# Where the low parts of q and k are split and dealt, and where the weights stand in the DMA queue, in a fused attention and MoE kernel

## The chip, the cores and the metric

The kernel runs on one core of a Trainium2 chip. The metric is the device time of one launch in microseconds (us). All times here are of that core. TensorE is called PE, VectorE DVE, ScalarE ACT, GpSimd POOL, and SyncE, which only issues DMAs here, SP.

## The reference

Three layers follow one another. Attention has 4 x 8 = 32 heads of 576 tokens and head dimension 64; a score is kept where it is within tau = 0.02 of the row's maximum:

```python
scores = scale * np.matmul(q, k.transpose(0, 1, 3, 2))
thresh = np.max(scores, axis=-1, keepdims=True) - tau
scores = np.where(scores >= thresh, scores, -1000000000.0)
attn = np.exp(scores - np.max(scores, axis=-1, keepdims=True))
attn = attn / (np.sum(attn, axis=-1, keepdims=True) + 1e-09)
x = np.matmul(attn, v)                       # 32 heads; then 2304 tokens x 512
x = ((x @ w_a) * (x @ w_b)) @ w_out          # 512 -> 1536 -> 512
h = x @ w_in                                 # 512 -> 1024; then h * softmax(h),
out = layer_norm(h * softmax(h)) * g @ w_out2   # a layer norm with gain, 1024 -> 512
```

All of it is float32.

## The kernel before, in words

Each float32 operand of a matmul is split in two float32r parts: a high part (a copy to float32r, on ACT) and a low part (the operand less its high part, a subtraction on DVE or POOL). Products are summed from high x high, high x low and low x high.

**Attention** takes the first third of the time, one head after another; every engine has a function `step(i, j)` for head h = 4i + j (`ROLL` = 4), and the lists of the engines meet only through semaphores. A head has `NT` = 5 tiles ("slots", t = 0 to 4) of 128 queries or keys, the last of 64. In the slot t of head h, PE does, in this order:

- `scores` (L1002, L1003), four matmuls for a query tile of a later head: slot 0 takes tile 4 of head h + 1, and slots 1 to 4 take tiles 0 to 3 of head h + 2 (`early_tile`). They use one pair of PSUM banks, so they wait until DVE has reduced the tile before (`max_done`).
- `scores_t` (L1017, L1018), four matmuls for key tile t of head h, with the row's maximum already subtracted by two extra rows of the operand `qx`. In slot 0 they wait for those rows (`max_in`), and in slot t for the mask of tile t - 2 (`mask_done`).
- `values` (L1038), the product of probabilities and v, six or four matmuls; those of a head run on into the first three slots of the next.

That makes 20 + 20 + 28 = 68 matmuls for a head, each with 288 columns.

DVE's step has in each slot `score_max` (L763, the negated maximum of the scores tile) and then `mask` (L778, for the tile of the slot before). In slot 2 it also has `turn_max` (L771) between the two, which turns the maxima of head h + 1 to rows, and after the mask `low_qk` (L753) for head h + 3 (`AHEAD` = 3): 128 x 576 elements, q in the lower and k in the upper 64 partitions. ACT's step has `exps` (L548), `high_probs` (L556), `copy_head` (L563), `high_max` (L569), `high_v` (L541), and in slot 0 `high_qk` (L535) for head h + 3. POOL's step has `low_probs` (L479) for five tiles, `low_max` (L487) and `split_v` (L464).

**SP's queue.** The step for head h issues, strictly in order, each with its wait before it: `deal_high` of head h + 3 (L295, L296, L297 and L299; it waits for `qk_hi_done`), `store_max` of head h + 1 (L311, waits for `turn_max`), `deal_low` of head h + 3 (L305, L306, waits for `qk_lo_done`), `load_max` of head h + 1 (L316, waits until the store has landed in DRAM), `load_qk` of head h + 5 (L282), `load_v` (L287), `move_head` (L323), and `spread_sums` or `store_inverse` (L329, L334). Dealing copies the parts of q and k to the places in `ops` from which PE reads them. The buffers `qk_raw`, `qk_hi` and `qk_lo` have two places each. The maxima make the way from DVE over DRAM into the rows of `qx`:

```python
def store_max(i, j):
    sp.wait_ge(max_turned, h + 1)
    sp.dma_start(max_dram[h]..., max_turn[:, :]).then_inc(max_out[r], 16)
def load_max(i, j):
    sp.wait_ge(max_out[r], ...)
    sp.dma_start(ops[D:D + 2, 1, r, :]..., max_dram[h]...).then_inc(max_in[r], 16)
```

Ahead of its step for head 28, SP also issues `load_inverse(0, ...)` (L343, four DMAs) and `load_w(0)` (L401, three DMAs of 256 KB). The first are for the normalisation of the first chunk of tokens at the end of DVE's head 29; the others are the first block of `w_a`, `w_b` and `w_out`, which ACT splits at the ends of heads 30 and 31.

The **MoE** stage (L1055 to L1057 and L1117 to L1119) and the **last stage** (L1150 to L1178) follow. The diff does not touch them.

Of the kernel before, what the change touches and what calls it, by code (L numbers as in the profile page):

```python
# [16 lines left out]
F32 = mybir.dt.float32  # L17
F32R = mybir.dt.float32r
ALU = mybir.AluOpType
# [16 lines left out]
def build_program(nc, qkT, v_tiles, tau, w_a, w_b, w_o, w_in, w_out, g_col, eye, out):  # L36
    heads, D, S = qkT.shape[0], qkT.shape[1] // 2, qkT.shape[2]
# [4 lines left out]
    HALF = S // 2  # L42
# [13 lines left out]
    AHEAD = 3  # L56
    DEALT = 6 * 16
    ROLL = 4
# [9 lines left out]
    with outer:  # L68
# [16 lines left out]
        with ExitStack() as a:  # L85
            qk_raw = sb(a, "qk_raw", [P, 2, S])
# [191 lines left out]
        def _(sp):  # L278
            def load_qk(i, j):
                h = i * ROLL + j  # L280
                at_least(sp, qk_lo_done, h - 1)
                sp.dma_start(qk_raw[:, j % 2, :], qkT[h]).then_inc(qk_in[j % 2], 16)  # L282
# [3 lines left out]
                at_least(sp, v_lo_set, h - 1)  # L286
                sp.dma_start(v_raw[:, j % 2, :, :], v_tiles[h].rearrange("p (t d) -> p t d", d=D)).then_inc(v_in[j % 2], 16)  # L287

            def deal_high(i, j):
                h, r = i * ROLL + j, j % ROLL  # L290


                sp.wait_ge(qk_hi_done, h + 1)
                hi, o = qk_hi[:, j % 2, :].bitcast(F32), ops[:, :, r, :].bitcast(F32)
                sp.dma_start(o[0:D, 0, :], hi[0:D, :]).then_inc(ops_in[r], 16)  # L295
                sp.dma_start(o[D:P, 0, :], hi[0:D, :]).then_inc(ops_in[r], 16)  # L296
                sp.dma_start(o[0:D, 2:4, :], hi[D:P, :].rearrange("p (o s) -> p o s", o=1).to_broadcast([D, 2, S]))\  # L297
                  .then_inc(ops_in[r], 16)
                sp.dma_start(o[D:D + 2, 1, :], zeros[:, :]).then_inc(ops_in[r], 16)  # L299

            def deal_low(i, j):
                h, r = i * ROLL + j, j % ROLL
                lo, o = qk_lo[:, j % 2, :].bitcast(F32), ops[:, :, r, :].bitcast(F32)
                sp.wait_ge(qk_lo_done, h + 1)
                sp.dma_start(o[0:D, 1, :], lo[0:D, :]).then_inc(ops_in[r], 16)  # L305
                sp.dma_start(o[D:P, 2, :], lo[D:P, :]).then_inc(ops_in[r], 16)  # L306

# [44 lines left out]
            def step(i, j, deals=True, loads=True, more=True):  # L352
                first = isinstance(i, int) and i * ROLL + j == 0
                if deals:
                    deal_high(i, j + AHEAD)
                if more:
                    store_max(i, j + 1)
                if deals:
                    deal_low(i, j + AHEAD)
                if more:  # L360
                    load_max(i, j + 1)
                if loads:
                    load_qk(i, j + AHEAD + 2)
                if more and not (isinstance(i, int) and i * ROLL + j + 2 >= heads):
                    load_v(i, j + 2)
                if not first:
                    move_head(i, j - 1)
                if j % 2 == 0:
                    for_pair(spread_sums, i, j // 2 - 1)
                else:  # L370
                    for_pair(store_inverse, i, j // 2 - 1)
# [4 lines left out]
            sp.dma_start(tau_in[:, :], tau.to_broadcast([P, 1])).then_inc(consts_in, 16)  # L376
            sp.dma_start(gain[:, :], g_col).then_inc(consts_in, 16)
            sp.wait_ge(consts_set, CONSTS)
            deal_high(0, 1)
            deal_low(0, 1)  # L380
            load_qk(0, 2)
            load_v(0, 0)
# [1 line left out]
            load_qk(0, 3)  # L384
            load_max(0, 0)
            load_v(0, 1)
            deal_high(0, 2)
            deal_low(0, 2)
            load_qk(0, 4)
            for i in range(2):  # L390
# [12 lines left out]
            for i in (heads // ROLL - 2, heads // ROLL - 1):  # L403
                for j in range(ROLL):
                    h = i * ROLL + j
                    if h == PAIR * (LAST_PAIR_OF_CHUNK_0 + 2):

                        for r in range(2):
                            sp.wait_ge(inverse_out[r], 16 * (LAST_PAIR_OF_CHUNK_0 // 2 + (1 if r == 0 else 0)))
                        load_inverse(0, inverse_first)  # L410
                        load_w(0)
                    step(i, j, deals=(h + AHEAD < heads), loads=(h + AHEAD + 2 < heads), more=(h + 1 < heads))

            last = heads // ROLL - 1
            load_w(1)
# [114 lines left out]
        def _(act):  # L530
# [62 lines left out]
            def step(i, j):  # L593
                final = isinstance(i, int) and i == last
                for t in range(NT):
                    exps(i, j, t)
                    if t == 2 and not (isinstance(i, int) and i * ROLL + j == 0):
                        copy_head(i, j - 1)
                    if t >= 1:
                        high_probs(i, j, t - 1)  # L600
                    elif not (isinstance(i, int) and i * ROLL + j == 0):
                        high_probs(*((i, j - 1) if j else (i - 1, ROLL - 1)), NT - 1)
                    if t == 0 and not (final and j + 1 >= ROLL):
                        high_max(i, j + 1)
                    if t == 0 and not (final and j + AHEAD >= ROLL):
                        high_qk(i, j + AHEAD)
                    if t == NT - 1 and not (final and j + 1 >= ROLL):
                        high_v(i, j + 1)
                    if final:
                        early(j, t)  # L610
# [9 lines left out]
            high_qk(0, 2)  # L620
            act.wait_ge(consts_set, CONSTS)
            high_v(0, 0)

            last = heads // ROLL - 1
            for i in range(2):
# [119 lines left out]
        def _(dve):  # L745
# [1 line left out]
            dve.memset(max_cols[:, :].bitcast(F32), 0.0).then_inc(ones_set, 1)  # L747
            dve.memset(neg_max[:, :, :], 0.0).then_inc(ones_set, 1)

            def low_qk(i, j):  # L750
                h = i * ROLL + j
                dve.wait_ge(qk_hi_done, h + 1)
                dve.tensor_tensor(qk_lo[:, j % 2, :], qk_raw[:, j % 2, :], qk_hi[:, j % 2, :].bitcast(F32),  # L753
                                  ALU.subtract).then_inc(qk_lo_done, 1)

            def score_max(i, j, t, ps=s_ps):
                h = i * ROLL + j
# [55 lines left out]
            def step(i, j):  # L813
                final = isinstance(i, int) and i == last
                for t in range(NT):
                    ei, ej, et = early_tile(i, j, t)
                    if not (final and ej >= ROLL):
                        score_max(ei, ej, et)
                    if t == 2 and not (final and j + 1 >= ROLL):
                        turn_max(i, j + 1)  # L820
                    if t >= 1:
                        mask(i, j, t - 1)
                    elif not (isinstance(i, int) and i * ROLL + j == 0):
                        mask(i, j - 1, NT - 1)
                    if t == 2 and not (final and j + AHEAD >= ROLL):
                        low_qk(i, j + AHEAD)
                    if t == 3 and j % 2 == 1:
                        for_pair(invert, i, j // 2 - 1)
                    if final and (j, t) == (1, NT - 1):

                        for r in range(ROLL):
                            dve.wait_ge(head_moved[r], 16 * (heads // ROLL - 1))
                        normalize(0, inverse_first)
                    if final and j == 2 and 1 <= t <= NK:
                        low_x(0, (t - 1,))
                    if final and j == 3 and t < 2:
                        low_w(0, (t,))
# [414 lines left out]
```

## Time and profile before

| | us |
|---|---|
| median of 3 runs (1034.27 to 1036.06) | 1034.49 |
| the profiled execution: its own time | 1037.56 |
| its span | 1035.7 |
| attention, from start to the last mask of head 31 | 362.2 |
| PE busy | 984.2 (95%) |
| DVE / ACT / POOL busy | 570.5 / 435.8 / 276.1 |

The span is what the trace covers; the execution's own time is 1.9 us more. The profiled execution took 3.07 us more than the median of the three others. A matmul's busy time overlaps its neighbour's, so that a PE shown as busy does not tell how fast it goes; the distance of starts does. In the rows below "<-" after an idle time names what ended it.

### The profile page before, as it was taken

The page shows a single profiled execution, that of the slowest core. Times are in us where ns is not written, and L with a number is a line of the kernel's source. Part 1 is how long each engine was busy: PE and PEld are TensorE (multiplying, and loading weights), DVE is VectorE, ACT ScalarE, POOL GpSimd, SP SyncE. Part 2 cuts the span into 40 slices and gives each one's busy share as a digit, 9 for nine tenths or more (in the row PEclk, how much of TensorE's full clock was granted, in tenths as well). Part 3 has the DMA queues.
Part 4 walks back from the last instruction along what each step waited for, and adds up shares of the span by engine and source line. Part 5 has one row for each costly group of instructions (what it writes and reads, how often), then busy time and mean ns, then how long its engine had stood idle before and what let it go on. Part 6 is the DMA issues. An engine that isn't in the chain of part 4 may idle for free.

```text
span 1035.7 us, 16686 instructions
## 1 busy us (share of the span) xinstructions
PE 984.2 (95%) x5776; PEld 923.9 (89%) x5776; DVE 570.5 (55%) x909; ACT 435.8 (42%) x771; POOL 276.1 (27%) x252
## 2 busy tenths in 40 slices
PE   5999999999997899999999999999999999999998
PEld 4888888888887799999999999999999878888886
DVE  5888888888886864412221221321213576665564
ACT  2777778787775753311211211211213332222321
POOL 1778787777775710000000000000000000000000
PEclk9999999999998899999999999999999999999999
DMA  6566665666564154301001000000010200000000
GB/s 155 126 152 146 149 146 149 147 147 149 145 150 124 30 159 131 94 17 32 0 0 30 0 6 24 0 0 0 0 65 16 82 21 20 20 20 20 29 22 31
DMA packets 51580, 71.34 MB, mean 69 GB/s; under 512 B 14558, under 2 KB 24926, under 8 KB 51548
## 3 DMA queue, kind: packets, MB, share of 16 engines
q1 hardware_dynamic: 51548, 70.95, 26.2%
q8 instruction: 16, 0.26, 0.1%
q14 instruction: 16, 0.13, 0.0%
HBM read 33.25 MB, written 5.32 MB: 37 GB/s over the span
## 4 chain that ended last, share of the span: by engine, by line
PE 82%; DVE 8%; issue 6%; DMA 1%; SPq 1%; POOL 1%; ACT 0%; DVEq 0%; POOLq 0%; ACTq 0%
PE PS L1055 10%; PE PS L1057 10%; PE PS L1056 10%; PE PS L1038 7%; PE PS L1117 5%; PE PS L1119 5%; PE PS L1118 5%; PE PS L1002 4%; PE PS L1003 3%; PE PS L1017 3%; PE PS L1176 3%; PE PS L1178 3%; PE PS L1177 3%; PE PS L1152 3%; PE PS L1150 3%
## 5 line engine op out<-in xcount | busy, mean ns | idle before, releaser
L479 POOL TENSOR_TENSOR p_lo<-prob,p_hi 128x576 fp32r<-128x576 f32 x128 | 186.8, 1461 | 54.9 <-ACT p_hi L556 54.4
L1055 PE MATMUL PS<-x_hi,w_ab_rolled 128*128 128x384 f32 x576 | 192.4, 334 | 0.0
L1056 PE MATMUL PS<-x_lo,w_ab_rolled 128*128 128x384 f32 x576 | 192.4, 334 | 0.0
L1057 PE MATMUL PS<-x_hi,w_ab_rolled 128*128 128x384 f32 x576 | 192.4, 334 | 0.0
L873 DVE TENSOR_TENSOR gate<-gate,PS 128x384 f32<-128x384 f32 x72 | 39.9, 554 | 254.6 <-ACT gate L644 254.6
L763 DVE TENSOR_REDUCE neg_max<-PS 128x1 f32<-128x576 f32 (+1 forms) x160 | 120.0, 750 | 56.1 <-PE PS L1003 56.0
L644 ACT ACTIVATE gate<-PS 128x384 f32<-128x384 f32 x72 | 35.4, 492 | 270.1 <-PE PS L1057 270.1
L556 ACT ACTIVATE p_hi<-prob 128x576 fp32r<-128x576 f32 (+1 forms) x160 | 109.2, 683 | 55.3 <-DVE prob L778 54.4
L1002 PE MATMUL PS<-ops 128*128 128x288 f32 (+1 forms) x320 | 98.2, 321 | 34.3 <-DVE neg_max L763 25.7
L778 DVE SCALAR_TENSOR_TENSOR prob<-PS,neg_tau,prob 128x576 f32<-128x576 f32 (+1 forms) x160 | 127.7, 799 | 0.7 <-ACT prob L548 0.7
L516 POOL MEMSET halfpow<- 128x1 f32 x1 | 0.1, 99 | 447.1 <-PE PS L1119 447.1
L548 ACT ACTIVATE prob<-PS 128x576 f32<-128x576 f32 (+1 forms) x160 | 103.2, 645 | 31.3 <-PE PS L1018 26.8
L1057 PEld LDWEIGHTS PS<-x_hi,w_ab_rolled 128*128 128x128 f32 x576 | 108.1, 188 | 0.0
L1055 PEld LDWEIGHTS PS<-x_hi,w_ab_rolled 128*128 128x128 f32 x576 | 108.1, 188 | 0.0
L1056 PEld LDWEIGHTS PS<-x_lo,w_ab_rolled 128*128 128x128 f32 x576 | 108.1, 188 | 0.0
L1017 PE MATMUL PS<-ops 128*128 128x288 f32 (+1 forms) x320 | 97.6, 319 | 9.0 <-DMA ops<-max_dram 4.8
L1002 PEld LDWEIGHTS PS<-ops 128*128 128x128 f32 (+1 forms) x320 | 60.0, 187 | 45.6 <-DVE neg_max L763 36.2
L1117 PE MATMUL PS<-g_hi,w_od 128*128 128x384 f32 x288 | 96.2, 334 | 0.0
L1118 PE MATMUL PS<-g_lo,w_od 128*128 128x384 f32 x288 | 96.2, 334 | 0.0
L1119 PE MATMUL PS<-g_hi,w_od 128*128 128x384 f32 x288 | 96.2, 334 | 0.0
L1003 PE MATMUL PS<-ops 128*128 128x288 f32 (+1 forms) x320 | 93.9, 307 | 0.0
L1018 PE MATMUL PS<-ops 128*128 128x288 f32 (+1 forms) x320 | 91.8, 301 | 0.0
(90 smaller groups left out, 1813.5 us busy)
## 6 DMA issues: line engine op xcount, KB each, us to landing
qk_raw<-qkT_dram SPq DMA_DIRECT2D x32, 288.0 KB, 2.9
ops<-qk_hi SPq DMA_DIRECT2D x62, 144.0 KB
ops<-qk_hi SPq DMA_DIRECT2D x31, 288.0 KB
ops<-qk_lo SPq DMA_DIRECT2D x62, 144.0 KB
v_raw<-v_tiles_dram SPq DMA_DIRECT2D x32, 160.0 KB, 2.9
xT<-head_sb SPq DMA_DIRECT2D x32, 144.0 KB, 3.0
out_dram<-o_sb SPq DMA_DIRECT2D x18, 256.0 KB, 2.0
stage<-inverse_dram SPq DMA_DIRECT2D x20, 192.0 KB, 3.9
```

Source lines behind the costliest of these rows:

```text
L479: pool.tensor_tensor(dst, prob[0:n, r, :], p_hi[0:n, r, :].bitcast(F32), ALU.subtract).then_inc(p_lo_done, 1)
L763: dve.tensor_reduce(out=neg_max[0:n, j % 2, t:t + 1], in_=ps[0:n, :, 0:HALF], axis=AX_XY, op=ALU.max, negate=True).then_inc(max_done, 1)
L778: dve.scalar_tensor_tensor(out=e, in0=ps[0:n, :, 0:HALF], scalar=neg_tau[0:n, 0:1], in1=e, op0=ALU.is_ge, op1=ALU.mult).then_inc(mask_done, 1)
L1002: pe.matmul(ps[0:n, b, 0:HALF], qq[:, r, queries], kk[:, r, cols], start=True, stop=False)
L1003: ins = pe.matmul(ps[0:n, b, 0:HALF], qx[:, r, queries], kx[:, r, cols], start=False, stop=True)
L1017: pe.matmul(ps[0:n, b, 0:HALF], kk[:, r, keys], qq[:, r, cols], start=True, stop=False)
L1055: pe.matmul(bank, w[:, 0, :], x_hi[:, k, :], start=(k == 0), stop=False)
L1056: pe.matmul(bank, w[:, 0, :], x_lo[:, k, :], start=False, stop=False)
L1057: ins = pe.matmul(bank, w[:, 1, :], x_hi[:, k, :], start=False, stop=(k == NK - 1))
L1117: pe.matmul(bank, w[:, 0, :], g_hi[:, f % 2, :], start=(f == 0), stop=False)
L1118: pe.matmul(bank, w[:, 0, :], g_lo[:, f % 2, :], start=False, stop=False)
L1119: ins = pe.matmul(bank, w[:, 1, :], g_hi[:, f % 2, :], start=False, stop=(f == NF - 1))
```

## The change

It makes four edits.

- DVE: `low_qk` of head h + 3 is made in two halves of 288 columns each, one as the last thing of slot 0 and one as the last of slot 1, in place of one instruction in slot 2. Only the second half raises `qk_lo_done`.
- ACT: `high_qk` moves from slot 0, where it was for head h + 3, to slot 3, for head h + 4. `high_qk(0, 3)` is added ahead of the first step.
- SP: in each step both deals now come first, ahead of `store_max`, and the first of them waits for `qk_lo_done` in place of `qk_hi_done`; `load_qk` goes ahead of `load_max`.
- SP, near the end: the loads of `inverse_first` go behind the step of head 28; `w_a`'s first block goes behind the step of head 29, and those of `w_b` and `w_out` behind the step of head 30.

```diff
--- before.py
+++ after.py
@@ -286,11 +286,11 @@
                 at_least(sp, v_lo_set, h - 1)
                 sp.dma_start(v_raw[:, j % 2, :, :], v_tiles[h].rearrange("p (t d) -> p t d", d=D)).then_inc(v_in[j % 2], 16)
 
-            def deal_high(i, j):
+            def deal_high(i, j, split=qk_lo_done):
                 h, r = i * ROLL + j, j % ROLL
 
 
-                sp.wait_ge(qk_hi_done, h + 1)
+                sp.wait_ge(split, h + 1)
                 hi, o = qk_hi[:, j % 2, :].bitcast(F32), ops[:, :, r, :].bitcast(F32)
                 sp.dma_start(o[0:D, 0, :], hi[0:D, :]).then_inc(ops_in[r], 16)
                 sp.dma_start(o[D:P, 0, :], hi[0:D, :]).then_inc(ops_in[r], 16)
@@ -301,7 +301,8 @@
             def deal_low(i, j):
                 h, r = i * ROLL + j, j % ROLL
                 lo, o = qk_lo[:, j % 2, :].bitcast(F32), ops[:, :, r, :].bitcast(F32)
-                sp.wait_ge(qk_lo_done, h + 1)
+                if isinstance(h, int) and h < ROLL:
+                    sp.wait_ge(qk_lo_done, h + 1)
                 sp.dma_start(o[0:D, 1, :], lo[0:D, :]).then_inc(ops_in[r], 16)
                 sp.dma_start(o[D:P, 2, :], lo[D:P, :]).then_inc(ops_in[r], 16)
 
@@ -353,14 +354,13 @@
                 first = isinstance(i, int) and i * ROLL + j == 0
                 if deals:
                     deal_high(i, j + AHEAD)
+                    deal_low(i, j + AHEAD)
                 if more:
                     store_max(i, j + 1)
-                if deals:
-                    deal_low(i, j + AHEAD)
+                if loads:
+                    load_qk(i, j + AHEAD + 2)
                 if more:
                     load_max(i, j + 1)
-                if loads:
-                    load_qk(i, j + AHEAD + 2)
                 if more and not (isinstance(i, int) and i * ROLL + j + 2 >= heads):
                     load_v(i, j + 2)
                 if not first:
@@ -376,7 +376,7 @@
             sp.dma_start(tau_in[:, :], tau.to_broadcast([P, 1])).then_inc(consts_in, 16)
             sp.dma_start(gain[:, :], g_col).then_inc(consts_in, 16)
             sp.wait_ge(consts_set, CONSTS)
-            deal_high(0, 1)
+            deal_high(0, 1, qk_hi_done)
             deal_low(0, 1)
             load_qk(0, 2)
             load_v(0, 0)
@@ -384,7 +384,7 @@
             load_qk(0, 3)
             load_max(0, 0)
             load_v(0, 1)
-            deal_high(0, 2)
+            deal_high(0, 2, qk_hi_done)
             deal_low(0, 2)
             load_qk(0, 4)
             for i in range(2):
@@ -403,13 +403,16 @@
             for i in (heads // ROLL - 2, heads // ROLL - 1):
                 for j in range(ROLL):
                     h = i * ROLL + j
+                    step(i, j, deals=(h + AHEAD < heads), loads=(h + AHEAD + 2 < heads), more=(h + 1 < heads))
                     if h == PAIR * (LAST_PAIR_OF_CHUNK_0 + 2):
 
                         for r in range(2):
                             sp.wait_ge(inverse_out[r], 16 * (LAST_PAIR_OF_CHUNK_0 // 2 + (1 if r == 0 else 0)))
                         load_inverse(0, inverse_first)
-                        load_w(0)
-                    step(i, j, deals=(h + AHEAD < heads), loads=(h + AHEAD + 2 < heads), more=(h + 1 < heads))
+                    if h == heads - 3:
+                        load_w(0, (0,))
+                    if h == heads - 2:
+                        load_w(0, (1, 2))
 
             last = heads // ROLL - 1
             load_w(1)
@@ -602,8 +605,8 @@
                         high_probs(*((i, j - 1) if j else (i - 1, ROLL - 1)), NT - 1)
                     if t == 0 and not (final and j + 1 >= ROLL):
                         high_max(i, j + 1)
-                    if t == 0 and not (final and j + AHEAD >= ROLL):
-                        high_qk(i, j + AHEAD)
+                    if t == 3 and not (final and j + AHEAD + 1 >= ROLL):
+                        high_qk(i, j + AHEAD + 1)
                     if t == NT - 1 and not (final and j + 1 >= ROLL):
                         high_v(i, j + 1)
                     if final:
@@ -620,6 +623,7 @@
             high_qk(0, 2)
             act.wait_ge(consts_set, CONSTS)
             high_v(0, 0)
+            high_qk(0, 3)
 
             last = heads // ROLL - 1
             for i in range(2):
@@ -747,11 +751,14 @@
             dve.memset(max_cols[:, :].bitcast(F32), 0.0).then_inc(ones_set, 1)
             dve.memset(neg_max[:, :, :], 0.0).then_inc(ones_set, 1)
 
-            def low_qk(i, j):
-                h = i * ROLL + j
-                dve.wait_ge(qk_hi_done, h + 1)
-                dve.tensor_tensor(qk_lo[:, j % 2, :], qk_raw[:, j % 2, :], qk_hi[:, j % 2, :].bitcast(F32),
-                                  ALU.subtract).then_inc(qk_lo_done, 1)
+            def low_qk(i, j, cols=slice(0, S)):
+                h = i * ROLL + j
+                if cols.start == 0:
+                    dve.wait_ge(qk_hi_done, h + 1)
+                ins = dve.tensor_tensor(qk_lo[:, j % 2, cols], qk_raw[:, j % 2, cols],
+                                        qk_hi[:, j % 2, cols].bitcast(F32), ALU.subtract)
+                if cols.stop == S:
+                    ins.then_inc(qk_lo_done, 1)
 
             def score_max(i, j, t, ps=s_ps):
                 h = i * ROLL + j
@@ -822,8 +829,8 @@
                         mask(i, j, t - 1)
                     elif not (isinstance(i, int) and i * ROLL + j == 0):
                         mask(i, j - 1, NT - 1)
-                    if t == 2 and not (final and j + AHEAD >= ROLL):
-                        low_qk(i, j + AHEAD)
+                    if t < 2 and not (final and j + AHEAD >= ROLL):
+                        low_qk(i, j + AHEAD, slice(t * HALF, (t + 1) * HALF))
                     if t == 3 and j % 2 == 1:
                         for_pair(invert, i, j // 2 - 1)
                     if final and (j, t) == (1, NT - 1):
```

## Rows read from the trace of the kernel before

**Rows 1.** The page, part 1: busy us (share of the span) and instructions.
```profile
PE 984.2 (95%) x5776; PEld 923.9 (89%) x5776; DVE 570.5 (55%) x909; ACT 435.8 (42%) x771; POOL 276.1 (27%) x252
```

**Rows 2.** Waits, 100 to 300 us: waiter <- releaser: us in total, times, longest.
```profile
PE PS L1002 <- DVE neg_max L763: 16.1, 20, 0.9
...
SPq L295 <- ACT qk_hi L535: 43.5, 19, 2.7
```

**Rows 3.** Timeline, PE, one head: start us, us, instruction [idle before].
```profile
198.33 0.35 PE L1017 MATMUL PS<-ops 128*128 128x288 f32 x1
...
205.99 0.40 PE L1002 MATMUL PS<-ops 128*128 128x288 f32 x1 [0.74 <-DVE neg_max L763]
...
208.62 0.34 PE L1017 MATMUL PS<-ops 128*128 128x288 f32 x1
```

**Rows 4.** Timeline, DVE, the same head.
```profile
200.44 0.76 DVE L763 TENSOR_REDUCE neg_max<-PS 128x1 f32<-128x576 f32 x1 [0.44 <-PE PS L1003]
201.11 0.81 DVE L778 SCALAR_TENSOR_TENSOR prob<-PS,neg_tau,prob 128x576 f32<-128x576 f32 x1
...
203.78 1.49 DVE L753 TENSOR_TENSOR qk_lo<-qk_raw,qk_hi 128x576 fp32r<-128x576 f32 x1
205.20 0.74 DVE L763 TENSOR_REDUCE neg_max<-PS 128x1 f32<-128x576 f32 x1
```

**Rows 5.** Timeline, POOL, the same head; then L753 over the run, ns min/median/max.
```profile
200.80 1.44 POOL L479 TENSOR_TENSOR p_hi<-prob,p_hi 64x576 fp32r<-64x576 f32 x1 [0.46 <-ACT p_hi L556]
...
203.23 1.43 POOL L479 TENSOR_TENSOR p_lo<-prob,p_hi 128x576 fp32r<-128x576 f32 x1
...
L753 DVE TENSOR_TENSOR qk_lo<-qk_raw,qk_hi x31: 750/1536/1673, 7.0 to 317.2; 128x576 fp32r<-128x576 f32 x31
```

**Rows 6.** Timeline, the DMA queue of SP, the same head.
```profile
201.42 0.47 SPq L295 DMA_DIRECT2D ops<-qk_hi  x1
...
204.18 0.63 SPq L311 DMA_DIRECT2D max_dram<-max_turn  x1
205.30 0.51 SPq L305 DMA_DIRECT2D ops<-qk_lo  x1
...
206.56 0.37 SPq L316 DMA_DIRECT2D ops<-max_dram  x1
```

**Rows 7.** Timeline, DVE: the transposes of the maxima of heads 2 and 29.
```profile
37.45 0.20 DVE L771 STREAM_TRANSPOSE max_turn<-max_cols 128x32 f32<-128x32 f32 x1
...
316.43 0.20 DVE L771 STREAM_TRANSPOSE max_turn<-max_cols 128x32 f32<-128x32 f32 x1
```

**Rows 8.** Timeline, SP's queue: steps 28 and 29.
```profile
313.29 2.67 SPq L343 DMA_DIRECT2D inverse_first<-inverse_dram  x4
...
325.83 0.27 SPq L316 DMA_DIRECT2D ops<-max_dram  x1
...
334.39 0.61 SPq L311 DMA_DIRECT2D max_dram<-max_turn  x1
336.42 0.26 SPq L316 DMA_DIRECT2D ops<-max_dram  x1
```

**Rows 9.** Timeline, PE: heads 28 and 29, and a later stall.
```profile
311.86 0.29 PE L1017 MATMUL PS<-ops 128*128 128x288 f32 x1
...
327.25 0.61 PE L1017 MATMUL PS<-ops 128*128 128x288 f32 x1 [4.83 <-DMA ops<-max_dram]
...
343.71 0.61 PE L1017 MATMUL PS<-ops 128*128 128x288 f32 x1 [2.84 <-DVE prob L778]
```

**Rows 10.** Windows: us, PE, PEld, DVE, ACT, POOL busy (x), PEclk, DMA share, GB/s.
```profile
198.38:204.93 6.55, 6.55 (x50) 6.50 (x50) 5.60 (x8) 5.78 (x12) 5.52 (x6) 1.00 0.61 162
...
325.40:332.20 6.80, 4.95 (x20) 4.86 (x21) 1.12 (x2) 1.54 (x4) 2.12 (x3) 0.50 0.17 49
342.50:349.30 6.80, 5.59 (x23) 5.44 (x24) 6.17 (x8) 3.87 (x8) 3.88 (x4) 0.50 0.02 2
```

## The prediction, made before the changed kernel ran

> **What bounds the kernel now.** I read the page first: PE is busy 95% of the span [rows 1], so only what PE waits for can be won. The list of waits from 100 to 300 us names one such wait of weight: `scores` waits for `score_max`, 20 times, 16.1 us [rows 2], about 0.8 us a head. The timeline of one head shows its place. Call T the start of `scores_t` in slot 0. T is 198.33 in this head and 208.62 in the next [rows 3], a period of 10.29; over the 27 periods from head 2 to head 29 the transposes give (316.43 - 37.45)/27 = 10.33 [rows 7]. Fifty matmuls follow one another without a gap in 6.55 us [rows 10], 0.131 each, so 68 need 8.9 to 9.0 us. The rest, 1.3 us, is mostly the pause before 205.99 [rows 3]. DVE explains it: `low_qk` takes 203.78 to 205.27, so `score_max` of slot 3 starts only at 205.20 [rows 4]. `low_qk` itself takes 0.75 alone and 1.54 in the median [rows 5]. In this head POOL's instruction ran from 203.23 to 204.66, and `low_qk` ended 0.61 after that [rows 4, 5]: DVE waited for POOL.
>
> The second thing to see is the way of the maxima. SP issues `store_max` at 204.18 and `load_max` at 206.56 [rows 6], and PE starts `scores_t` of the next head at 208.62, 2.06 later. The bare way, with the queue otherwise idle, is 336.42 - 334.39 = 2.03 from store to load [rows 8] and 327.25 - 325.83 = 1.42 from load to PE [rows 8, 9]. So this way is already near its limit: what removes the pause on DVE makes PE ask for the maxima 1 us earlier, and the change doesn't store them earlier but later.
>
> **The change part by part.**
>
> *Lows in halves.* Removed from slot 2: one instruction of 1.49 and the pause of about 1.1 us. Added: two halves. The 0.61 after POOL's end is the stream of 576 elements, so 0.31 for 288; alone, 0.75 - 0.61 = 0.14 more, 0.45. In slot 1 the half follows the mask, which ends at 201.92 [rows 4]. POOL runs from 200.80 to 202.24 [rows 5], so the half ends at 202.55, T + 4.2; with POOL idle it would be 201.84 + 0.45, T + 3.96. I take T + 4.1. The half of slot 0 lies in an idle stretch of DVE before 200.44 [rows 4]; if that cover goes, `score_max` of slot 1 slips by some 0.2, which PE doesn't need yet.
>
> A rule weighs against halves. The Trainium skill ("VectorE: DVE Perf Modes", section on the TRN2 errata) says that instructions reading SBUF pay a fixed time each and should have 512 elements or more. By its figure of 58 cycles + 288 at 0.96 GHz a half would be 0.36 us alone, an estimate from that page, and the sum below 0.09 less a head; no run here shows a half.
>
> *High parts a head ahead.* One copy of the same size moves from slot 0 to slot 3 of ACT, and one is added before step 0, while PE waits for the first maxima anyway. Nothing: ACT is busy 5.60 of 6.55 us [rows 10] and only the mask side waits behind it. It makes the halves free of `qk_hi_done`. Its own wait, for the deals of head h + 2, is for DMAs of the step before. If that cover goes, `exps` slip, and the mask after them.
>
> *Both deals ahead of the store.* This carries the sum. Before, `deal_high` starts at 201.42, before the lows exist (SP waited for the highs, 43.5 us over 19 heads [rows 2]), and the store only stands behind four DMAs. After, all six DMAs wait for the second half, and the store stands behind all six. Their cost on SP: 204.18 - 201.42 = 2.76 for the highs and 206.56 - 205.30 = 1.26 for the lows, up to the next issue [rows 6]; together 4.02, of which a few tenths are the gaps that end them. I take 3.9 (bounds 3.6 and 4.1).
>
> *The loop this closes.* The second half follows mask 0, mask 0 follows `exps` 0, and that follows `scores_t` 0, which is T. So each T sets the next one:
> - T to the end of the second half: 4.1 (3.96 to 4.2);
> - six deals: 0.05 + 3.9 (3.65 to 4.1);
> - store to load: 2.03 bare, at most 206.56 - 204.18 = 2.38 [rows 6]; I take 2.05, as DMAs of the lows travel before it;
> - load to PE: 1.42 bare, 2.06 in the loaded head; I take 1.9, nearest to the loaded head, since `load_qk` (288 KB) now goes just ahead of it.
>
> The sum is 12.0 us (11.0 to 12.8), against 10.33 now: 1.67 more a head, though PE has 9.0 us of work. PE would stand some 3.0 us in one piece before each T. `load_qk` ahead of `load_max` costs nothing itself: its issue lies in the wait for the store.
>
> *What the pause does to the clock.* Two stretches of the attention show a granted clock of 0.50, the 1.2 GHz level: 325.4 to 332.2 and 342.5 to 349.3 [rows 10]. They go with PE's pauses of 4.83 and 2.84 us [rows 9]. The usual pauses of about 1 us never lower it. At the low level a matmul takes 5.59/23 = 0.243 [rows 10] in place of 0.131. Fourteen of them stand between T and the scores that slot 1's `score_max` needs, so the loop grows by up to 14 x 0.11 = 1.5 us. A pause of 3.0 is near the 2.84 that lowered the clock. But a head at the low clock takes up to 3 us more for its own matmuls and so leaves a pause of only about 1.5, between the two sizes seen. I take it that every second head is slow, with 1.2 more: 0.6 a head on average, a period of 12.6.
>
> *Weights behind the maxima.* Before, seven DMAs from 313.29 on stand ahead of step 28, and `load_max` comes at 325.83 [rows 8]: T of head 28 to T of head 29 takes 327.25 - 311.86 = 15.39 [rows 9]. After, this period is an ordinary one, 12.6: -2.8. Later loads of weights: `w_b` would be issued some 3 us before ACT wants it; nothing, and if late, ACT's heads 30 and 31 slip by at most 2 us. The clock's loss after head 29 I leave, since an ordinary pause of the new kind stands there too.
>
> **The sum.** Steps 0 to 27 give 28 periods: 28 x (12.6 - 10.33) = +63.6. With -2.8 for step 28 that is +60.8. On the profiled execution's own 1037.56 this makes 1098.4; it stands 3.07 above the median, so against the median 1034.49 I forecast 1095.3.
>
> **The rivals.**
> - *The same loop, clock untouched.* Period 12.0: 28 x 1.67 - 3.4 = +43.4, 1078. For it: a pause of 3.0 may fall so that nothing is lowered. Against: 2.84 did it once.
> - *The same loop, clock lowered in every head.* Period 13.5: 28 x 3.17 - 1.9 = +86.9, 1121. This is a mechanism of this kernel if even a 1.5 us pause lowers the clock; the two sizes seen leave that open. (The Trainium skill, "TensorE: Matmul & The Clock Gate", section on HAM oscillation, tells of kernels that wait for a DMA in every tile and restart each tile at the low clock; by that rule the 1121 would hold.) No steady stretch here shows it.
> - *A shorter loop.* All terms near their lower bounds, 11.2: 28 x 0.87 - 4.2 = +20.2, 1055.
> - *Faster.* The maxima are in time, and the pause of `score_max` goes: the period falls to 9.3, and T to T of step 28 too. 28 x (-1.03) - 6.1 = -34.9, 1000. It needs the store issued by T + 9.3 - 3.95 = T + 5.35, where the deals end only at T + 8.05. It decides if all six deals are issued in 1.2 us; 2.76 and 1.26 in [rows 6] speak against that.
> - *The change doesn't do what it says.* If the high part a head ahead is held by its buffers, the half of slot 0 waits and the old pattern stays, within 0.2% of now, the least that a measurement of this kernel tells from no change.
>
> **How the numbers follow.** Every second head slow 0.43; clock untouched 0.24; every head slow 0.14; the shorter loop 0.12; faster 0.05; no change 0.02. The likeliest gives 1095. The range runs from the shorter loop to the loop that is slow in every head, 1056 to 1122, which leaves out some of their outer halves and the last two. Faster 0.05, same 0.02, slower 0.93.
>
> **What would show it.** In the profile after: PE's idle time before L1017 put down to the DMA of `max_dram`, about 3 us in nearly each head, and the wait before L1002 gone; SP's `store_max` about 3.9 us behind the first deal; transposes 12 to 13 us apart; stretches of clock 0.5 all through attention, and the MoE stages as long as before. It is wrong if transposes are under 10.3 apart, or if `store_max` isn't issued behind L306, or if the wait stands elsewhere.

## The result and the profile after

The changed kernel takes 1112.20 us (median of 4, 1109.77 to 1119.37), the kernel before 1035.28 beside it: the ratio is 1.074, with a 95% interval of 1.071 to 1.078. The forecast was slower, 1095, with a range of 1056 to 1122. The profiled execution took 1110.94 us of its own, 73.4 more than the 1037.56 of before.

The page first, parts 1, 2 and 4 (busy time, granted clock in 40 slices, chain that ended last):

```profile
PE 1015.8 (92%) x5776; PEld 953.1 (86%) x5776; DVE 577.0 (52%) x938; ACT 431.7 (39%) x771; POOL 273.0 (25%) x252
...
PEclk8898888889898888999999999999999999999999
...
PE 68%; DMA 10%; SPq 10%; DVE 6%; issue 5%; POOL 1%; ACT 0%; DVEq 0%; POOLq 0%; ACTq 0%
```

The chain of the kernel before:

```profile
PE 82%; DVE 8%; issue 6%; DMA 1%; SPq 1%; POOL 1%; ACT 0%; DVEq 0%; POOLq 0%; ACTq 0%
```

PE is busy for longer, 1015.8 against 984.2 [rows 1], though it executes the same 5776 matmuls: a first sign of a lower clock. The clock's tenths show it, 8 in most slices of the attention, which ends at 435.6 us. The chain now runs for a tenth each through DMA and SP's queue, where it had 1% of either.

The lines of the program have moved by 7 or less: `scores` is L1009 here, `scores_t` L1024, `score_max` L770, `mask` L785, `turn_max` L778 and the halves L758; on SP the deals are L295 to L299, L306 and L307, `store_max` L312 and `load_max` L317. In the experiments some lines move by a few more.

The list of waits, 100 to 300 us (waiter <- releaser: us in total, times, longest):

```profile
PE PS L1024 <- DMA ops<-max_dram: 33.1, 15, 3.3
...
PE PS L1009 <- DVE neg_max L770: 1.8, 7, 0.3
```

It answers to [rows 2]: the wait of `scores` for `score_max` fell from 16.1 us to 1.8, and a wait of `scores_t` for the maxima took its place, 15 times for 33.1 us, 2.2 each. Now one head in SP's timeline, against [rows 6]:

```profile
209.81 0.48 SPq L295 DMA_DIRECT2D ops<-qk_hi  x1
...
213.07 0.60 SPq L307 DMA_DIRECT2D ops<-qk_lo  x1
213.86 0.65 SPq L312 DMA_DIRECT2D max_dram<-max_turn  x1
...
215.94 0.27 SPq L317 DMA_DIRECT2D ops<-max_dram  x1
```

PE's timeline, the starts T of three heads, against [rows 3]:

```profile
205.79 0.40 PE L1024 MATMUL PS<-ops 128*128 128x288 f32 x1 [1.16 <-DMA ops<-max_dram]
...
217.72 0.39 PE L1024 MATMUL PS<-ops 128*128 128x288 f32 x1 [2.49 <-DMA ops<-max_dram]
...
231.29 0.39 PE L1024 MATMUL PS<-ops 128*128 128x288 f32 x1 [2.18 <-DMA ops<-max_dram]
```

And DVE's, mask 0 and the second halves, with L758 over the whole run below them (ns min/median/max):

```profile
208.61 0.81 DVE L785 SCALAR_TENSOR_TENSOR prob<-PS,neg_tau,prob 128x576 f32<-128x576 f32 x1
209.34 0.45 DVE L758 TENSOR_TENSOR qk_lo<-qk_raw,qk_hi 128x288 fp32r<-128x288 f32 x1
...
222.35 0.45 DVE L758 TENSOR_TENSOR qk_lo<-qk_raw,qk_hi 128x288 fp32r<-128x288 f32 x1
```

```profile
L758 DVE TENSOR_TENSOR qk_lo<-qk_raw,qk_hi x60: 440/682/1098, 6.9 to 393.4; 128x288 fp32r<-128x288 f32 x58, 128x576 fp32r<-128x576 f32 x2
```

This is the loop that the forecast described, readable link by link. From T = 205.79, mask 0 ends at 209.42 and the second half at 209.79. SP issues the first deal 0.02 later, the sixth at 213.07, the store at 213.86, the load at 215.94, and PE starts the next head at 217.72. The period is 11.93 us. The next one, 217.72 to 231.29, takes 13.57, and the windows say why (us, then PE, PEld, DVE, ACT, POOL busy, granted clock, DMA share, GB/s):

```profile
205.79:217.72 11.93, 9.44 (x69) 8.96 (x69) 9.89 (x15) 7.91 (x14) 9.28 (x8) 1.00 0.51 121
217.72:231.29 13.57, 11.21 (x68) 10.37 (x69) 9.46 (x15) 7.88 (x14) 8.03 (x7) 0.87 0.51 122
218.40:221.80 3.40, 3.40 (x16) 3.33 (x15) 0.85 (x2) 1.31 (x3) 1.80 (x3) 0.50 0.13 33
```

In the first head the clock is at its full level all through; in the second it is at the half level, 1.2 GHz, from 218.4 to 221.8, just behind the pause. There the second half ends at 222.80, T + 5.08 in place of T + 4.00.

The transposes of the maxima of heads 2 and 29, which answer to [rows 7]:

```profile
39.86 0.20 DVE L778 STREAM_TRANSPOSE max_turn<-max_cols 128x32 f32<-128x32 f32 x1
...
394.77 0.20 DVE L778 STREAM_TRANSPOSE max_turn<-max_cols 128x32 f32<-128x32 f32 x1
```

(394.77 - 39.86)/27 = 13.14 us a head. So 27 periods take 75.9 us more than before. For the ends of the attention it is better to go by T, since the transpose now stands about 1.6 us later in its head. The T of heads 28 and 29:

```profile
388.57 0.40 PE L1024 MATMUL PS<-ops 128*128 128x288 f32 x1 [1.69 <-DMA ops<-max_dram]
...
401.38 0.40 PE L1024 MATMUL PS<-ops 128*128 128x288 f32 x1 [1.84 <-DMA ops<-max_dram]
```

Up to T of head 1 the changed kernel takes 0.8 us more, and from there to T of head 28 the 75.9. T of head 28 to T of head 29 takes 12.81 in place of 15.39 [rows 9], 2.6 less, which is the moved weights; what is left of the attention takes 0.7 less. The sum is 73.4, the whole difference of the two profiled executions; what follows the attention takes 673.5 us in both.

### The profile page after: what moved, and what is told of

Its sections match the earlier page's. It is cut to its first block, busy times and chain, and to the rows that moved or that the text cites. A ratio compares the mean times of both kernels' runs of the same rounds, so it can differ in the third digit from the quotient of the medians.

```text
span 1109.1 us, 16715 instructions
## 1 busy us (share of the span) xinstructions
PE 1015.8 (92%) x5776; PEld 953.1 (86%) x5776; DVE 577.0 (52%) x938; ACT 431.7 (39%) x771; POOL 273.0 (25%) x252
## 4 chain that ended last, share of the span: by engine, by line
PE 68%; DMA 10%; SPq 10%; DVE 6%; issue 5%; POOL 1%; ACT 0%; DVEq 0%; POOLq 0%; ACTq 0%
PE PS L1064 9%; PE PS L1063 9%; PE PS L1062 9%; DMA max_dram<-max_turn 6%; PE PS L1126 5%; PE PS L1125 5%; PE PS L1124 4%; DMA ops<-max_dram 4%; PE PS L1045 4%; PE PS L1183 3%; PE PS L1185 3%; PE PS L1184 3%; PE PS L1159 3%; PE PS L1157 3%; PE PS L1158 3%
## 5 line engine op out<-in xcount | busy, mean ns | idle before, releaser
L482 POOL TENSOR_TENSOR p_lo<-prob,p_hi 128x576 fp32r<-128x576 f32 x128 | 182.3, 1428 | 78.1 <-ACT p_hi L559 76.5
L770 DVE TENSOR_REDUCE neg_max<-PS 128x1 f32<-128x576 f32 (+1 forms) x160 | 120.0, 752 | 123.1 <-PE PS L1010 121.3
L1024 PE MATMUL PS<-ops 128*128 128x288 f32 (+1 forms) x320 | 107.6, 349 | 67.8 <-DMA ops<-max_dram 62.0
L1024 PEld LDWEIGHTS PS<-ops 128*128 128x128 f32 (+1 forms) x320 | 64.8, 203 | 82.9 <-DVE prob L785 41.7
L785 DVE SCALAR_TENSOR_TENSOR prob<-PS,neg_tau,prob 128x576 f32<-128x576 f32 (+1 forms) x160 | 127.8, 800 | 0.7 <-ACT prob L551 0.7
L1009 PE MATMUL PS<-ops 128*128 128x288 f32 (+1 forms) x320 | 99.9, 325 | 17.3 <-DVE ops L849 6.6
L1025 PE MATMUL PS<-ops 128*128 128x288 f32 (+1 forms) x320 | 99.4, 322 | 0.0
L1010 PE MATMUL PS<-ops 128*128 128x288 f32 (+1 forms) x320 | 97.4, 317 | 0.0
```

Of the source, the lines that this page charges most:

```text
L482: pool.tensor_tensor(dst, prob[0:n, r, :], p_hi[0:n, r, :].bitcast(F32), ALU.subtract).then_inc(p_lo_done, 1)
L770: dve.tensor_reduce(out=neg_max[0:n, j % 2, t:t + 1], in_=ps[0:n, :, 0:HALF], axis=AX_XY, op=ALU.max, negate=True).then_inc(max_done, 1)
L785: dve.scalar_tensor_tensor(out=e, in0=ps[0:n, :, 0:HALF], scalar=neg_tau[0:n, 0:1], in1=e, op0=ALU.is_ge, op1=ALU.mult).then_inc(mask_done, 1)
L1024: pe.matmul(ps[0:n, b, 0:HALF], kk[:, r, keys], qq[:, r, cols], start=True, stop=False)
```

## The experiments

All ratios are against the kernel before, run on the same chip beside them (1036.17 for the first four, 1036.43 for the last three). Theory: the loop from T over the halves, the deals, the store and the load sets the period, and the pause that it leaves lowers the clock. Rivals: the halves and DVE's waits for POOL are at fault; the clock costs nothing; the order is harmless and only the late wait costs.

**order_undone: the changed kernel with SP's old order.**

```diff
                     deal_high(i, j + AHEAD)
-                    deal_low(i, j + AHEAD)
                 if more:
                     store_max(i, j + 1)
+                if deals:
+                    deal_low(i, j + AHEAD)
+                if more:
+                    load_max(i, j + 1)
                 if loads:
                     load_qk(i, j + AHEAD + 2)
-                if more:
-                    load_max(i, j + 1)
```

> The changed kernel with the old order in SP's step (high deals, store_max, low deals, load_max, load_qk); deal_high still waits for the second half. Theory (the loop from T over the halves, the deals, the store and the load back to T sets the period): the store is issued 1.3 us earlier, the loop at the full clock is 10.7 in place of 12.0 us, PE's pause before scores_t falls under 2 us and the clock drops in fewer heads; 1045 if it never drops, 1075 if it drops in half of the heads, I expect 1058. Rival (the halves on DVE and their waits for POOL make the heads long): over 1100, since the halves are unchanged.

Measured: 1040.73 us, ratio 1.004 (1.002 to 1.005). SP's timeline of one head:

```profile
202.66 0.48 SPq L295 DMA_DIRECT2D ops<-qk_hi  x1
...
204.49 0.67 SPq L299 DMA_DIRECT2D ops<-zeros  x1
205.44 0.65 SPq L312 DMA_DIRECT2D max_dram<-max_turn  x1
...
207.53 0.28 SPq L317 DMA_DIRECT2D ops<-max_dram  x1
```

The store now comes 2.78 us behind the first deal and not 4.05. Of the 27 heads from head 2 to head 28, 25 ran wholly at the full clock; their period is 10.75 on average, as forecast from the loop (10.7). The pause before `scores_t` fell to 0.6 to 1.4 us in nearly all heads, and behind such a pause the clock stayed up: of the attention only four stretches were low. So the time came out below my 1058, near the 1045 that I gave for a clock that never drops. The halves are the same as in the changed kernel; the rival that blames them has fallen. SP's order is worth 71 us here (the edit puts `load_qk` behind `load_max` again too; that part was not run by itself). Of them 28 x 1.22 = 34 are the loop (11.97 to 10.75), and the rest is put down to the clock, which the next run measures by itself.

**pause_filled: the changed kernel, PE kept at work in the pause.** Sixteen matmuls a head are added (heads 2 to 29) whose result `scores_t` overwrites; the wait for the mask goes ahead of them.

```diff
+                at_least(pe, mask_done, NT * h + t - 1)
+                if t == 0:
+                    for _ in range(16):
+                        pe.matmul(ps[0:n, 0, 0:HALF], kk[:, r, keys], qq[:, r, 0:HALF], start=True, stop=True)
                 if t == 0:
                     pe.wait_ge(max_in[r], 16 * (i + 1))
-                at_least(pe, mask_done, NT * h + t - 1)
```

> The changed kernel with 16 more matmuls a head on PE, in slot 0 between the mask's wait and the wait for the maxima; their result is overwritten by scores_t. Theory (of the 13.15 us a head, 12.0 are the loop and the rest is the lowered clock): the granted clock stays at 1.0, the transposes stand 12.0 apart, and the median falls by 28 x 1.15 = 32 us to 1080. Rival (the clock falls beside the path and costs nothing): 1112 or slower, by up to the 2.1 us a head of added work.

Measured: 1082.12 us, ratio 1.045 (1.043 to 1.047): 30 us less than the changed kernel, with 448 matmuls more. The same window, 100 to 300 us, of the changed kernel:

```profile
100.00:300.00 200.00, 165.18 (x1035) 155.02 (x1034) 139.27 (x211) 119.18 (x214) 123.44 (x108) 0.88 0.48 114
```

and of this one:

```profile
100.00:300.00 200.00, 193.31 (x1391) 183.30 (x1390) 153.21 (x233) 131.43 (x233) 137.27 (x117) 1.00 0.54 128
```

The granted clock is 1.00 in place of 0.88. The period is 12.11 us, within 0.2 of the loop at the full clock (11.97). So of the 73 to 77 us that the change cost, about 30 are the lowered clock. The rival that it costs nothing has fallen.

**order_alone: the kernel before with SP's new order.** Only the step's list is changed, to that of the change; the lows stay in one piece in slot 2, and the highs are dealt as soon as they exist.

```diff
                     deal_high(i, j + AHEAD)
+                    deal_low(i, j + AHEAD)
                 if more:
                     store_max(i, j + 1)
-                if deals:
-                    deal_low(i, j + AHEAD)
-                if more:
-                    load_max(i, j + 1)
                 if loads:
                     load_qk(i, j + AHEAD + 2)
+                if more:
+                    load_max(i, j + 1)
```

> The kernel before with one edit: in SP's step both deals stand ahead of store_max, and load_qk ahead of load_max; lows in one piece in slot 2, highs waiting for qk_hi_done, weights as before. Theory (what matters is that the store stands behind the low deals): store at T + 8.2, load at T + 10.3, next T at 12.1; with the clock lowered in most heads 13.2, so 1034.5 + 28 x 2.9 = 1115. Rival (the order matters little while the highs are dealt early; the late wait of deal_high costs): under 1060.

Measured: 1105.22 us, ratio 1.066 (1.063 to 1.070). SP's timeline:

```profile
205.33 0.48 SPq L295 DMA_DIRECT2D ops<-qk_hi  x1
...
210.16 0.51 SPq L305 DMA_DIRECT2D ops<-qk_lo  x1
210.71 0.59 SPq L306 DMA_DIRECT2D ops<-qk_lo  x1
211.50 0.65 SPq L311 DMA_DIRECT2D max_dram<-max_turn  x1
...
213.57 0.27 SPq L316 DMA_DIRECT2D ops<-max_dram  x1
```

Here SP stands idle from 207.83 to 210.16 for the lows, though DVE turns the maxima ahead of them, and the store is issued only 0.79 behind the start of the last low deal. The period is 12.64 on average, from 11.4 to 14.4. I had expected 1115; the clock was low in fewer heads than I assumed: of the 26 heads from head 2 to head 27, in 12. So the new order does harm also with the lows in one piece in slot 2.

This run tells something of the clock too. PE's pause before T is on average 1.9 us here and 2.2 in the changed kernel, but 14 of the 26 heads ran at the full clock. Those stand behind pauses of 1.44 to 2.32 us, the 12 with a low stretch behind pauses of 1.79 to 2.85. One head at the full clock, its T and its window:

```profile
138.41 0.39 PE L1016 MATMUL PS<-ops 128*128 128x288 f32 x1 [2.32 <-DMA ops<-max_dram]
```

```profile
138.41:148.50 10.09, 9.63 (x68) 8.93 (x68) 7.38 (x12) 7.06 (x13) 6.35 (x6) 1.00 0.47 104
```

The two kinds overlap, so the length of the pause alone does not decide the clock.

**weights_alone: the kernel before, with only the weights and `inverse_first` moved** behind the steps of heads 28 to 30.

```diff
+                    step(i, j, deals=(h + AHEAD < heads), loads=(h + AHEAD + 2 < heads), more=(h + 1 < heads))
                     if h == PAIR * (LAST_PAIR_OF_CHUNK_0 + 2):
                         ...
                         load_inverse(0, inverse_first)
-                        load_w(0)
-                    step(i, j, deals=(h + AHEAD < heads), loads=(h + AHEAD + 2 < heads), more=(h + 1 < heads))
+                    if h == heads - 3:
+                        load_w(0, (0,))
+                    if h == heads - 2:
+                        load_w(0, (1, 2))
```

> The kernel before with one edit: the loads of inverse_first and of the first weights behind the steps of heads 28, 29 and 30, as in the change. Theory: the period from head 28 to head 29 falls from 15.4 to 10.3 us and the clock isn't lowered behind it (up to 3 us more): 1027 to 1030. Rival (the first weights come late to ACT and give it back): 1034.

Measured: 1029.91 us, ratio 0.994 (0.992 to 0.996), 6.3 us less. SP's timeline of step 28:

```profile
317.57 0.71 SPq L311 DMA_DIRECT2D max_dram<-max_turn  x1
...
320.24 0.44 SPq L316 DMA_DIRECT2D ops<-max_dram  x1
...
322.36 2.66 SPq L343 DMA_DIRECT2D inverse_first<-inverse_dram  x4
```

`load_max` follows the store after 2.67 us, and the four of `inverse_first` stand behind both; before, it came at 325.83 [rows 8]. PE's wait of 4.83 us [rows 9] is gone, and so is the low stretch of the clock behind it. This edit is good, and the weights that come later cost nothing.

**highs_early: the changed kernel with the high deals let go early.** The order is that of the change. PE raises a new semaphore once a head, behind the last `scores_t`, so that SP knows that the places in `ops` are free.

```diff
+        through = sem("through")
 ...
-                sp.wait_ge(split, h + 1)
+                sp.wait_ge(qk_hi_done, h + 1)
+                at_least(sp, through, h - AHEAD)
 ...
-                if isinstance(h, int) and h < ROLL:
-                    sp.wait_ge(qk_lo_done, h + 1)
+                sp.wait_ge(qk_lo_done, h + 1)
 ...
+                    if (t, part) == (1, 0):
+                        ins.then_inc(through, 1)
```

> The changed kernel, order of SP's step as in the change, but deal_high waits for qk_hi_done and for a new semaphore that PE raises once a head behind its last scores_t (so that the places in ops are free), and deal_low waits for the lows. Theory (the deals cost only because they start behind the second half): the four high deals go out about T, the low ones from T + 4.2 to T + 5.4, the store at T + 5.4, the next T at about 9.4; 28 x (13.15 - 9.4) = 105 off 1112, so 1007. Rival (six deals ahead of the store are too many whenever they start): 1040 or more.

Measured: 1016.06 us, ratio 0.981 (0.979 to 0.982). SP's timeline:

```profile
209.18 0.53 SPq L297 DMA_DIRECT2D ops<-qk_hi  x1
...
211.16 0.65 SPq L301 DMA_DIRECT2D ops<-zeros  x1
213.27 0.50 SPq L307 DMA_DIRECT2D ops<-qk_lo  x1
213.82 0.59 SPq L308 DMA_DIRECT2D ops<-qk_lo  x1
214.61 0.65 SPq L313 DMA_DIRECT2D max_dram<-max_turn  x1
...
216.68 0.26 SPq L318 DMA_DIRECT2D ops<-max_dram  x1
```

The high deals go out at the head's start, when SP has nothing else to do, and only two DMAs lie between the lows and the store: 1.34 us in place of 4.05. It takes the period from 13.14 to 9.84 and 96 us from the changed kernel. So six deals ahead of the store are not too many; six that all start behind the second half are. My size was off: I expected 9.4 and 1007. The loop no longer sets the period: from 100 to 290 us `scores_t` waits for the maxima in only 3 heads, for 1.2 us in all.

**highs_early_between: the same, with the store between the high and the low deals, and `load_max` ahead of `load_qk` again.**

```diff
                     deal_high(i, j + AHEAD)
-                    deal_low(i, j + AHEAD)
                 if more:
                     store_max(i, j + 1)
-                if loads:
-                    load_qk(i, j + AHEAD + 2)
+                if deals:
+                    deal_low(i, j + AHEAD)
                 if more:
                     load_max(i, j + 1)
+                if loads:
+                    load_qk(i, j + AHEAD + 2)
```

> As the kernel highs_early, and store_max between the high and the low deals, load_max ahead of load_qk, as before the change. Theory: the store goes out as soon as the maxima are turned, T + 4.9, the maxima are back by T + 8.9, and PE's own 9.0 us and short waits set the period, 9.2 to 9.4; 1000 to 1007. Rival (DVE and POOL lock each other out twice a head now and take the place of the old pause): a period of 10 or more, over 1025.

Measured: 1013.54 us, ratio 0.978 (0.976 to 0.979): the fastest with the next, 23 us less than the kernel before. SP's timeline and, below it, PE's waits from 100 to 280 us:

```profile
204.67 0.65 SPq L314 DMA_DIRECT2D max_dram<-max_turn  x1
205.36 0.51 SPq L308 DMA_DIRECT2D ops<-qk_lo  x1
...
206.74 0.27 SPq L319 DMA_DIRECT2D ops<-max_dram  x1
```

```profile
PEld PS L1027 <- DVE prob L788: 7.2, 38, 0.3
PEld PS L1012 <- DVE neg_max L773: 6.1, 14, 0.6
...
PE PS L1012 <- DVE neg_max L773: 2.4, 9, 0.3
```

No wait for the maxima is left on PE, and the granted clock is 1.000 over the whole run. The period is 9.80, not the 9.2 to 9.4 that I expected and not the 10 of the rival. PE now loses its time in many short waits, mostly of 0.1 to 0.3 us, for masks and reductions; which of DVE, ACT and POOL would have to be quicker was not tried.

**lows_whole: the last kernel, with `low_qk` in one piece at the end of slot 1.**

```diff
-                    if t < 2 and not (final and j + AHEAD >= ROLL):
-                        low_qk(i, j + AHEAD, slice(t * HALF, (t + 1) * HALF))
+                    if t == 1 and not (final and j + AHEAD >= ROLL):
+                        low_qk(i, j + AHEAD)
```

> As the kernel highs_early_between, but low_qk in one piece at the end of slot 1. Theory of the halves (one piece of 1.1 to 1.5 us makes score_max late wherever it stands, a half doesn't): DVE reduces slot 2's scores about 0.8 us late, PE pauses before scores of slot 3; a period near 10.1, 1027. Rival (only the place mattered, the halves are worth nothing): the same time as highs_early_between within 3 us.

Measured: 1013.74 us, ratio 0.978 (0.976 to 0.980), the same as with halves. POOL's and DVE's timelines around the piece, and the piece (L761) in heads of 100 to 290 us:

```profile
202.20 1.43 POOL L485 TENSOR_TENSOR p_hi<-prob,p_hi 64x576 fp32r<-64x576 f32 x1 [0.17 <-POOL p_lo L485]
```

```profile
203.32 0.91 DVE L761 TENSOR_TENSOR qk_lo<-qk_raw,qk_hi 128x576 fp32r<-128x576 f32 x1
204.16 0.74 DVE L773 TENSOR_REDUCE neg_max<-PS 128x1 f32<-128x576 f32 x1
```

```profile
L761 DVE TENSOR_TENSOR qk_lo<-qk_raw,qk_hi x19: 749/915/1070, 105.2 to 281.5; 128x576 fp32r<-128x576 f32 x19
```

The rival was right here: with the piece at the end of slot 1, the halves are worth nothing. What the place is worth by itself was not run: between weights_alone (1029.91) and this kernel lie the place, the edit on ACT and the earlier high deals. In slot 2 the piece took 1.54 us in the median, because POOL was in the first half of an instruction of 1.43 [rows 4, 5]. At the end of slot 1 POOL is near the end of one (203.63), and the piece ends 0.60 behind that: 0.92 in the median. The next `score_max` starts at 204.16, in time.

## Why the prediction was right, and where its size was off

**The loop** was right as a mechanism and, at the full clock, in each term. Of the 27 heads from head 2 to head 28, five ran at the full clock in the profile after. Four of them give on average: T to the end of the second half 4.00 us (forecast 4.1), first deal to store 4.06 (3.9), store to load 2.16 (2.05), load to PE 1.74 (1.9). The sum is 11.97 against 12.0. In the fifth (72.84 to 85.37, 12.53 us) the deals took 4.70. order_undone shortens one link by 1.4 us on average, and the period follows by 1.2; highs_early shortens it by 2.7, until the loop no longer sets the period. PE's pause behind a head at the full clock was forecast at 3.0 and is mostly 2.5, since PE is busy for 9.44 us of such a head and not for 9.0.

**The share of slow heads** is the step that failed. I wrote "I take it that every second head is slow, with 1.2 more: 0.6 a head on average". Of the 27 heads 22 were slow. These have 13.38 us on average; their way to the end of the second half takes 5.35, 1.35 more than at the full clock, close to my 1.2. So the share was wrong and the price was about right. The reason that I gave, that a slow head leaves a pause of only 1.5, didn't hold. My "up to 3 us more" for a slow head's own matmuls goes with a low stretch of nearly 7 us, as both stretches of [rows 10] are. Here most of them lasted 3.4 us (218.4 to 221.8 is one), so a slow head lost about half as much on PE, still left a pause of 2.1 us on average, and the next one was mostly slow again. Why the share is 22 of 27 stays open. Within this run the pauses nearly separate the two kinds: the five heads at the full clock stand behind pauses of 1.16, 1.44, 1.49, 1.60 and 1.70 us, the other 22 behind pauses of 1.69 to 3.29. But order_alone has 14 heads of 26 at the full clock behind pauses of up to 2.32. My "every second head" would have fitted that run; it had no ground in the trace of before, so the size of the forecast rested on a guess.

That step is worth 27 x (13.14 - 12.6) = 14.6 us. Up to T of head 1 the kernel lost 0.8 us where I had one period's 2.3, step 28 gained 2.6 where I had 2.8, and what is behind it gained 0.7 where I had nothing. Together, 14.6 - 1.5 + 0.2 - 0.7, this is the 12.6 us between the 60.8 that I summed and the 73.4 measured between the profiled executions.

**A reading** was wrong: I gave ACT 5.60 us of 6.55 from [rows 10], which is DVE's; ACT's is 5.78. No number was made from it. The bounds of the range stand 1 us above the 1055 and 1121 of the sums behind them.

**The edit on ACT**, costed at nothing, was not run by itself. Over the whole profile after, only two waits are put down to it (L538), of 0.9 and 0.5 us. **The halves** had the price forecast (0.45 us in the clear, up to 1.10 behind POOL) but bought nothing, which the prediction left open. The rule of the Trainium skill against instructions of under 512 elements ("VectorE: DVE Perf Modes", section on the TRN2 errata) is borne out in so far: 0.44 us is the least for 288 elements in the profile after, over half of the 0.75 for 576, and the cut gained nothing. My estimate of 0.36 for a half, from that section's 58 cycles, was too low; the section itself says that this figure falls short for a single operation.

**The weights** were forecast at 2.8 us inside the new loop and gave 2.6 there; by themselves they measured 6.3.

**The rivals.** "Clock untouched" is what pause_filled makes of the loop: 1082, where I had put 1078. "Slow in every head", 1121, is nearer to the measured 1112 than the likeliest case was, 9 us against 17; its period of 13.5 against 12.6 is nearer to 13.14 too. So the range held because it reached to a rival that I gave 0.14. The section of the Trainium skill that stood beside it ("TensorE: Matmul & The Clock Gate", section on HAM oscillation) tells of a kernel whose wait in each tile is longer than its work in it, so it did not by itself carry the 1121, as I had it, to pauses of 1.5 us. Here PE pauses for some 2 us in 13, and most heads restarted at the low clock all the same, but not each one. "A shorter loop" asked for terms near their lower bounds; the only one below its likeliest size by more than 0.1 was load to PE, 1.74. "Faster" needed the six deals in 1.2 us; they take 4.05.

## What to carry to other kernels

In a queue that issues strictly in order, an instruction's wait holds up everything behind it, so what waits for late data belongs behind what the bounding engine asks for. The 0.5 to 0.7 us of issue of each deal are paid by whoever stands behind it. When the transfer behind a late wait closes a loop through the bounding engine, add up the whole loop; four links of known size gave the period at the full clock to 0.1 us. A regular pause of PE of 2 us or so cost here about 30 us of clock beside some 45 of the loop, so price it with both levels, and give the share of slow heads a wide range, since the pause's length does not settle it. Look for work that can start early before cutting a piece smaller.

## What the runs showed of the hardware that was not expected

- Pauses of PE of 1.7 to 3.3 us, once a head of about 13 us, lowered the clock in 22 of 27 heads; a stretch of 4.83 us or 2.84 us without work [rows 9] is not needed. In order_undone the two low stretches between 50 and 100 us stand behind its two longest pauses, 1.96 and 2.09, and its usual 0.6 to 1.4 left the clock up.
- Pauses of the same size do not always do it: in order_alone 14 of 26 heads stayed at the full clock, behind pauses of up to 2.32 us. What else decides was not tried.
- In the attention of the changed kernel 23 low stretches last 3.4 us and three 6.8, in the profile before both last 6.8; one of order_alone lasts 10.2 and one at the start of pause_filled 13.7.
- 448 more matmuls made the kernel 30 us faster (1112.20 to 1082.12), with the granted clock at 1.00 in place of 0.88 from 100 to 300 us.
- The load of the maxima, 4.5 KB, took 1.4 to 2.4 us from issue to PE's start, in the same place of the same loop; what of the other transfers makes the difference was not tried.
